# Four constant products ahead of the first two scores, and two weight chunks issued later

**Trace summary.** One profiled execution on the slowest core, in us unless ns is written; L12 is line 12 of the kernel. 1 busy time (PEld: TensorE's weight loads), 2 busy tenths in 40 slices (PEclk: granted clock), 3 DMA queues, 4 the chain that ended last, 5 costly groups with the idle time before them and its releaser, 6 DMA issues. The chain is left out here.

```text
span 539.8 us, 8987 instructions
## 1 busy us (share of the span) xinstructions
PE 526.2 (97%) x3362; PEld 456.3 (85%) x3362; DVE 317.4 (59%) x655; ACT 286.1 (53%) x579; POOL 35.1 (6%) x53
## 2 busy tenths in 40 slices
PE   8999999999999999999999999999999999999995
PEld 3566666667899998999999999899999999999993
DVE  4556666768664978966656474866534343344341
ACT  4577777765645776754546363756433333333340
POOL 5000000000722000000000000000002000020002
PEclk9799999999999999999999999999999999999999
DMA  5996474100587466466262622433001000010001
GB/s 116 249 272 154 132 207 159 24 1 1 186 296 263 151 239 235 156 233 226 88 234 79 236 78 79 151 122 118 0 2 58 2 0 1 0 59 1 0 2 59
DMA packets 51100, 63.01 MB, mean 117 GB/s; under 512 B 30512, under 2 KB 30544, under 8 KB 51056
## 3 DMA queue, kind: packets, MB, share of 16 engines
q1 hardware_dynamic: 48448, 57.38, 33.7%
q0 software_dynamic: 1520, 4.75, 2.4%
q10 hardware_dynamic: 1088, 0.30, 0.3%
HBM read 57.65 MB, written 4.77 MB: 116 GB/s over the span
## 5 line engine op out<-in xcount | busy, mean ns | idle before, releaser
L298 DVE TENSOR_TENSOR slot<-stage,slot 128x1024 fp32r<-128x1024 f32 x80 | 95.7, 1220 | 15.3 <-ACT slot L291 15.2
L1022 ACT ACTIVATE act_t<-ps,half 128x384 f32<-128x384 f32 x48 | 27.9, 581 | 109.4 <-PE ps L802 109.4
L291 ACT ACTIVATE slot<-stage 128x1024 fp32r<-128x1024 f32 x80 | 81.9, 1054 | 3.2 <-DMA stage<-in_moe_w_out_dram 1.6
L1379 DVE SCALAR_TENSOR_TENSOR act_t<-act_t 128x384 f32<-128x384 f32 x48 | 26.8, 558 | 91.5 <-ACT act_t L1022 91.5
L800 PE MATMUL ps<-y_t,slot 128*128 128x384 f32 x192 | 64.8, 338 | 0.0
L802 PE MATMUL ps<-y_t,slot 128*128 128x384 f32 x192 | 64.6, 336 | 0.0
L801 PE MATMUL ps<-y_t,slot 128*128 128x384 f32 x192 | 64.4, 335 | 0.0
L811 PE MATMUL ps<-slot,g_t 128*128 128x512 f32 x144 | 56.7, 394 | 0.7 <-DVE g_t L1372 0.7
L812 PE MATMUL ps<-slot,g_t 128*128 128x512 f32 x144 | 56.6, 393 | 0.0
L813 PE MATMUL ps<-slot,g_t 128*128 128x512 f32 x144 | 56.0, 389 | 0.0
L1085 DVE CUSTOM_DVE_ANT_0 sc<-ps,cb 128x128 f32<-128x128 f32 (+4 forms) x72 | 34.9, 517 | 31.6 <-PE ps L553 19.9
(11 more groups left out here) (193 smaller groups left out, 1079.7 us busy)
## 6 DMA issues: line engine op xcount, KB each, us to landing
stage<-in_moe_w_dram SPq DMA_DIRECT2D x32, 1024.0 KB, 5.5
cb<-c_scratch SPq DMA_DIRECT2D x7, 576.0 KB, 4.1
stage<-in_moe_w_in_dram SPq DMA_DIRECT2D x6, 512.0 KB, 3.8
stage<-in_moe_w_out_dram SPq DMA_DIRECT2D x6, 512.0 KB, 3.5
x_sorted<-x_scratch SPq DMA_DIRECT2D x9, 258.0 KB, 5.1
q_nat<-in_q_dram SPq DMA_DIRECT2D x16, 128.0 KB, 2.7
v_nat<-in_v_dram SPq DMA_DIRECT2D x16, 128.0 KB, 2.5
cb<-c_scratch SPq DMA_DIRECT2D x14, 144.0 KB, 4.2
```

What stands on the lines that cost most here:

```text
L291: nc.scalar.activation(s[:, 0, at], stages[n_buf][:, at], ACT.Copy).then_inc(w_hi, 1)
L298: nc.vector.tensor_tensor(s[:, 1, at], stages[stage_of(g)[0]][:, at], s[:, 0, at].bitcast(F32), ALU.subtract).then_inc(w_lo, 1)
```

**Old kernel.**

| what | before |
|---|---|
| time, median of three runs | 541.75 us |
| the profiled execution, its own time | 541.76 us |
| the profiled execution, span from first to last instruction | 539.8 us |
| mean granted TensorE clock over the span | 0.992 |
| TensorE busy | 526.2 us (97%) |
| VectorE busy | 317.4 us (59%) |
| ScalarE busy | 286.1 us (53%) |
| GpSimd busy | 35.1 us (6%) |
| moved by DMA | 63.01 MB |

**Computes.**

```python
def _attn_ref(q, k, v, f):
    scores = scale * np.matmul(q, k.transpose(0, 1, 3, 2))
    cum = np.cumsum(np.log(np.clip(f, 0.0001, 1.0)), axis=-1)
    decay = cum[:, :, :, None] - cum[:, :, None, :]
    scores = np.where(causal, -1000000000.0, scores + decay)
    attn = softmax(scores)                      # exp(scores - max) / (sum + 1e-09)
    return np.matmul(attn, v)

def _moe_ref(x, w_gate, w1, w2, capacity):      # 1152 tokens of 512, 8 experts of 1024
    h = np.maximum(np.einsum('ecd,edf->ecf', disp, w1), 0.0)
    y = np.einsum('ecf,efd->ecd', h, w2)
    ...                                         # out[i] = gate_w[i] * y[expert_idx[i], pos[i]]

def _moe2_ref(x, w_in, w_out):                  # 512 to 2048 and back
    h = x @ w_in
    g = np.where(pos, h, np.where(neg, 0.0, (h + beta) ** 2 / (4.0 * beta)))
    return g @ w_out
```

**Change tried.** In TensorE's program two constant products into bank 0 are added between the transposes of the first pair's keys and `score(0)`, and two into bank 4 between `score(0)` and `score(1)`; the two waits for the copies of the first part of the decay sums come ahead of `score(1)` instead of behind it. In SyncE's program the loads of weight chunks 1 and 2, which stood behind the loads of the fourth pair (`load_pair(3)`) and ahead of the loop over the pairs 2 to 7, go into that loop: chunk 1 behind the loads of its first turn, chunk 2 behind those of its second. Chunk 3 stays where it was, in the third turn.

```diff
             load_chunk(sp, 0)
             load_pair(3)
-            load_chunk(sp, 1)
-            load_chunk(sp, 2)
             for p in range(2, PAIRS):
                 load_decay(p)
                 load_v(p)
                 if p + 2 < PAIRS:
                     load_pair(p + 2)
-                if p == 4:
-                    load_chunk(sp, 3)
+                if p <= 4:
+                    load_chunk(sp, p - 1)
 ...
             transposed(0, 0)
             transposed(0, 1)
+            spin(2, 0)
             score(0)
-            score(1)
             pe.wait_ge(c0_a, 1)
             pe.wait_ge(c0_v, 1)
+            spin(2, 4)
+            score(1)
             spread_sums(256, S).then_inc(c0_ps, 1)
```

**Effect.** The edit saved 0.5% of the run time.

In one comparison on one chip the changed kernel took 539.65 us (median of five runs, 539.01 to 540.09) and the kernel before 541.97 us (five runs, 541.04 to 544.31). The ratio is 0.995, with a 95% interval of 0.9931 to 0.9969: 2.3 us faster, an effect that is clear of the noise. The profiled execution of the changed kernel took 539.12 us, with a span of 537.3 us.

A forecast was written before the change was run, and what follows sets the result against it. TensorE was taken to bound the kernel, its early scores waiting for VectorE; gains of 0.8, 0.8, 0.3 and 0.4 us make 2.3, less 0.3 for waits leaves 2.0 us. Predicted: 539.8 us, range 539.0 to 541.9.

The forecast's parts named there:

- The gaps as the cause of the low clock: TensorE's idle 0.61 and 0.60 us ahead of the first two scores make its clock fall from 1.00 to 0.50.
- The new products cost nothing: Ahead of the first two scores, each pair of constant products fills 0.47 us of a 0.6 us gap and delays nothing.
- The sum: Up to the fifth score, full clock shortens TensorE's path by 2.3 us; new waits on VectorE take 0.3, leaving 2.0 us.
- The 0.3 us held back: Part of the 2.3 us gained up to the fifth score that new waits on VectorE should take.
- The moved weight chunks should change nothing: Chunks, first cut at about 57 and 84 us, load well before; no attention engine waits for transfers in the first 130 us.

**Why the prediction was right in its size and wrong on the loads.**

**The main cause.** The kernel before ran from about 12.4 to 19.3 us at half of TensorE's clock, after two idle gaps of 0.6 us ahead of the first two scores. With four constant products in the gaps the clock stays full, and the fifth score starts 2.3 us earlier (2.53 us in the traces, less 0.26 us by which the start of the program differed). What follows it takes 518.3 us in both kernels. The median fell by 2.3 us, from 541.97 to 539.65 us. That the products do it is shown: with them taken out and the loads left in their new place, gaps and low clock were back and the kernel took 541.29 us, and in all four profiled kernels with products in both gaps the clock was full there. That this lead reaches the end is due to the moved loads: with the products in and the loads in their old place the kernel took 543.34 us in the median against 542.10 us for the kernel before, a ratio of 0.9999 (0.9974 to 1.0025) and no gain.

**The gaps as the cause of the low clock: right as far as the runs go.** With the first of the two gaps left open and the second filled, all four executions stayed at 539.2 to 540.1 us. With the second left open and the first filled, ten scattered from 539.3 to 542.1 us, the four longest with the lower mean clock (0.992 to 0.994, against 0.996 to 0.999 in the four shortest). The Trainium skill, page "TensorE: Matmul & The Clock Gate", section "A second HAM failure mode: psum-queue depth-cycling", describes a kernel in which short idle times between groups of products let the clock fall again. This case's trace agrees: gaps of no more than 0.61 us came ahead of the fall. But the products do two things at once, they shorten the idle time and add dense work, and no run separates these. Nor does the clock fall every time: two of 25 executions of the kernel before had a mean clock of 0.998, where 6.8 us at half clock would take off 0.006 alone.

**The new products cost nothing: right.** Two constant products were to take 0.47 us in each gap of 0.6 us. The row of each pair shows 0.59 us, a little more, and each pair ended 0.18 and 0.17 us before VectorE released the score behind it.

**The sum: right.** It counted how much earlier each score would start at the full clock, 2.3 us in all up to the fifth, less 0.3 us for new waits on VectorE. Taking off the 0.26 us at the start, the third score starts 0.72 us earlier (forecast 0.8), the fourth 1.85 us (forecast 1.9, made up of 0.8, 0.8 and 0.3), the fifth 2.27 us (forecast 2.3). The 0.3 us held back was not lost on top: TensorE does wait for it ahead of the third and fourth score, 0.39 and 0.37 us, but the terms had been counted to the moment at which VectorE releases each score, and so had these waits in them.

**"The moved weight chunks should change nothing": wrong, and the step that failed.** It rested on two observations: the chunks are cut long after they land, and no engine of the attention waits for a transfer in the first 130 us of the trace before. Both are true, and neither asks what stands behind the chunks in the queue. SyncE issued them just ahead of the third pair's decay sums. With 2 MB ahead, these sums took 8.0 to 9.3 us to land in the kernel before, the last of them at 38.4 us, and VectorE's maximum that reads them began at 38.60 us: 0.2 us of slack, and a list of waits doesn't show slack. With the products in and the loads in their old place, VectorE wanted the sums earlier and waited 3.1 us for them, TensorE paused for 2.67 us, and a stretch of some 3.4 us at half clock followed from 40.6 us on. With 1 MB ahead the sums landed in 6.6 to 7.1 us and the kernel took 539.20 us; with both chunks directly behind them, 4.2 to 5.1 us and 539.63 us. So it was the place in the queue and not the amount of early traffic. The Trainium skill, page "DMA: Bandwidth & Descriptors", section "Queues, rings and completion order", says that descriptors are consumed in ring order on each DMA engine; the landing times agree: a median of 4.6 us with nothing of the chunks ahead, 6.9 us with 1 MB, 8.7 and 9.6 us with 2 MB.

The forecast size came out right since the change contained both halves; for the loads that was luck. Had it been the products alone, the same argument would have forecast the same 2.0 us of gain and met none.

**What stays open.** The moved loads and waits without the products gained something too, 0.9983 (0.9970 to 0.9996), although the low clock was still there. In the profiled one the low stretch lasted 3.4 instead of 6.8 us, and the two chunks, which the kernel before issues only at 25.8 us, can't have done that; from the fifth score to the end it took the same 518.3 us. Four of the 25 executions of the kernel before in that comparison took 544.3 to 544.9 us, as long as those with the late decay sums, and none of the ten with the moved loads was above 541.71 us. It fits that the kernel before, with 0.2 us of slack, sometimes used it up. It fits too that its two executions with a mean clock of 0.998 took 540.8 and 540.9 us, like the best four with the products and the loads in their old place (540.5 to 540.9 us), and not 539.0 to 540.1 us as the changed kernel: a wait of some 1 us for the late sums would explain it (an estimate from these times). But no trace of any such execution was taken. Nor is it settled why the clock falls in some executions and not in others, in the kernel before and when only the first gap is filled.

**What to carry to other kernels.**

Look at the granted clock in the stretch where an engine seems merely busy: work at half clock hides as busy time, and a few products that nobody needs, put into gaps that another engine ends anyway, can buy it back. Before work is brought forward by some microseconds, compare the landing of each transfer that it consumes with the moment of its use, also where nothing waits; a load that is needed soon should not be issued behind a large one that is needed late. And test the halves of a change apart: here the products alone gained nothing, the moved loads alone some 0.8 us (of which part may not be theirs), and both together 2.3 us.

**What the runs showed of the hardware that was not expected.**

- The granted clock in the records reads 1.00 from the start, yet the first fourteen constant products took 5.0 to 6.2 us, 0.36 to 0.44 us each, where four of them take 1.04 us (0.26 each) at full clock and 1.89 us (0.47 each) at the low one. So the record seems to miss a low stretch at the start, whose length varies from execution to execution: the same fourteen took 5.02, 5.16, 5.42, 5.90 and 6.16 us in five profiles. It shifts all that follows by up to 1.1 us. The Trainium skill, page "TensorE: Matmul & The Clock Gate", section "What's actually happening", says that the throttled state is the default one and that activity releases it; the durations at the start agree, the clock in the records doesn't show it.
- With the products in and the loads in their old place, a pause of TensorE of 2.67 us at 37.5 us was followed by some 3.4 us at half clock, which began only once the engine was busy again, at about 40.6 us. The price of a late transfer was 4.28 us where the pause itself was 2.7.
